# Retention, FFN and routed experts on one core: when the leading expert's w2 is split, where the one-hot matrices are made, and what stands between the logits

## The diff under test

- SP loads quarters 2 and 3 of the leading expert when the 96 dot products of groups 0 and 1 are done (s_dot), not when the second gates are.
- In the third group both quarters 0 and 1 are split in block second, quarter 2 in block gates, the high part of quarter 3 at the end of block last (after all up products, s_b). VectorE splits the low part of quarter 3 in two halves between the last group's finished tiles. GpSimd splits nothing.
- `counts_a` becomes `counts_of`; it is made also for the 12 tiles of groups 0 and 1, in the last block of the third group. VectorE reads the counts (`known_counts`) and makes the rows and 12 of the 18 one-hot matrices there (`known_rows`), in buffers of their own (18, in the place of raw quarter 1). In that block `split_down` comes before the second half's product on both engines.
- The 12 products of the first up half of tile 0 stand between the logits tiles, three behind each of four (`lead_product`).
- VectorE's queue before the loop becomes: expert_tiles, hidden_low(0), rows_low(1), expert_order, positions, transposed_low(0), slot_places, hidden_low(1), rows_low(2), last_rows (6 one-hot matrices), slots, gate(0), transposed_low(1), make_plan, wait s_plan.
- TensorE's becomes: up_half(0,1), counts, rows_transposed(1), hidden_transposed(0), tile 1's up halves, rows_transposed(2), first half of down(0), slot_products (one wait for all 18 matrices), second half of down(0), hidden_transposed(1), both up halves of tile 2, rows_transposed(3), down(1), the plan's values, hidden_transposed(2).
- SP waits for the slot products too before it loads the next expert, since its quarter 1 overwrites the one-hot matrices.

```diff
+    def split_last_low(self, dve, half):
+        n = QUARTERS - 1
+        at = slice(QW // 2 * half, QW // 2 * half + QW // 2)
+        dve.wait_ge(self.s_wh, QUARTERS)
+        ins = dve.tensor_tensor(self.whl[:, 0, n, 1, at], self.raw[n][:, at], self.whl[:, 0, n, 0, at].bitcast(F32),
+                                ALU.subtract)
+        if half:
+            ins.then_inc(self.s_wl, 1)
+    def lead_product(self, pe, n):
+        t, part = n // 3, n % 3
+        if n == 0:
+            pe.wait_ge(self.s_xl, 1)
+            pe.wait_ge(self.s_wl, 1)
+        left = (self.xTh, self.xTh, self.xTl)[part][:, P * t:P * t + P]
+        ins = pe.matmul(self.ps_h[0][:, :], left, self.whl[:, 0, 0, part == 1, 512 * t:512 * t + 512],
+                        start=(n == 0), stop=(n == 3 * KD - 1), skip_group_check=True)
...
@@ SP
-        sp.wait_ge(s_gate, GROUPS - 1)
+        sp.wait_ge(s_dot, TILES * E * 2 + 1)
...
@@ ScalarE, a block of a group
+                if closing:
+                    split_down(Fi, Fp, par, skip)
                 evacuate(Fi, par, 1, opening, skip)
                 high(Fi, par, 1, skip)
-                if not opening:
+                if not opening and not closing:
                     split_down(Fi, Fp, par, skip)
...
-                if g == GROUPS - 1 and where in ("second", "gates"):
-                    ex.split_high(act, 0, int(where == "gates"))
+                if g == GROUPS - 1 and where == "second":
+                    ex.split_high(act, 0, 0)
+                    ex.split_high(act, 0, 1)
+                if g == GROUPS - 1 and where == "gates":
+                    ex.split_high(act, 0, 2)
+                if closing:
+                    act.wait_ge(s_b, 2 * GROUPS * FB)
+                    ex.split_high(act, 0, 3)
...
@@ VectorE
+        def known_counts():
+            dve.wait_ge(ex.s_cnt_b, 1)
+            dve.tensor_copy(ex.known["cnt"][:, :, :].rearrange("p i e -> p (i e)"),
+                            ps_a[:, HALF:HALF + (KNOWN + 1) * E]).then_inc(s_read_a, 1)
+        def known_rows():
+            b = ex.known
+            dve.wait_ge(s_read_a, 3)
+            link_a(dve.tensor_tensor(b["cnt"][:, TILES:KNOWN, :], b["cnt"][:, TILES:KNOWN, :],
+                                     ex.open_a[:, :].unsqueeze(1).broadcast_to([P, KNOWN - TILES, E]), ALU.add))
+            link_a(dve.tensor_tensor(b["w"][:, :, :], b["cnt"][:, 0:KNOWN, :], onehot[:, 0:KNOWN, :], ALU.mult))
+            link_a(dve.tensor_reduce(b["rank"][:, :], b["w"][:, :, :], AX.X, ALU.add))
+            link_a(dve.tensor_copy(b["rank_i"][:, :], b["rank"][:, :]))
+            link_a(dve.tensor_scalar(b["row_i"][:, :], b["rank_i"][:, :], P - 1, None, ALU.bitwise_and))
+            link_a(dve.tensor_copy(b["row"][:, :], b["row_i"][:, :]))
+            for i in range(KNOWN):
+                dve.tensor_scalar(ex.hot[i][:, :], ex.iota[:, :], b["row"][:, i:i + 1], None,
+                                  ALU.is_equal).then_inc(ex.s_hot, 1)
...
+                if closing:
+                    known_counts()
                 low(Fi, par, 0)
...
+                if closing:
+                    split_down(Fi, Fp, par, skip)
+                    known_rows()
...
             if i > 1:
                 finish_transposed_tile(GROUPS - 1, i - 2)
+                ex.split_last_low(dve, i // 2 - 1)
...
@@ TensorE, last_group
-            last.then_inc(s_lg, 1)
+                if i == TILES + 3:
+                    last.then_inc(s_lg, 1)
+                if i >= TILES:
+                    for n in range(3 * (i - TILES), 3 * (i - TILES) + 3):
+                        ex.lead_product(pe, n)
...
@@ TensorE, a block of a group
-                if g == 1 and where == "last":
-                    counts_a(Fi)
+                if g >= 1 and where == "last":
+                    counts_of(g, Fi, ex.s_cnt_b if g == 2 else ex.s_cnt_a)
...
+                if g == GROUPS - 1 and where == "last":
+                    pe.wait_ge(s_read_a, 3)
...
@@ SP, routed experts
         sp.wait_ge(s_order, 1)
+        sp.wait_ge(s_hotused, 1)
...
@@ GpSimd, routed experts
-        pool.wait_ge(s_wl, 2)
-        ex.split_low(pool, 0, 2)
         ex.gather(pool, 2, x2_rows)
-        pool.wait_ge(s_wl, 3)
-        ex.split_low(pool, 0, 3)
...
@@ TensorE, slot_products
             pe.wait_ge(s_col, 2)
+            pe.wait_ge(s_hot, NT)
             at = LOGITS + COUNTS
             for i in range(NT):
-                pe.wait_ge(s_hot, i + 1)
...
```

More of the change, by code:

```diff
@@ L40 @@
 OPEN = 3
+KNOWN = 2 * TILES
 SLOTS = (N + OPEN * P + E * (P - 1)) // P
@@ L155, in __init__ @@
                     for n in range(QUARTERS)]
+        at_hot = self.FREE + 4 * QW
+        self.hot = [at(f"hot{i}", [P, P], at_hot + 256 * i, BF16) for i in range(NT)]
+        at_hot += 256 * NT
+        self.known = {}
+        for name, shape, dt in (("cnt", [P, KNOWN + 1, E], F32), ("w", [P, KNOWN, E], F32), ("rank", [P, KNOWN], F32),
+                                ("rank_i", [P, KNOWN], I32), ("row_i", [P, KNOWN], I32), ("row", [P, KNOWN], F32)):
+            self.known[name] = at(f"known_{name}", shape, at_hot, dt)
+            at_hot += 512
+        assert at_hot <= self.FREE + 8 * QW
         self.xg = at("xg", [P, ROW], self.FREE + 8 * QW)
@@ L176, in __init__ @@
         self.s_h = sem("s_h")
+        self.s_hot = sem("s_hot")
+        self.s_cnt_b = sem("s_cnt_b")
         self.s_passed = sem("s_passed")
@@ L890, in step @@
                 ending = where == "first" and not first
+                closing = g == GROUPS - 1 and where == "last"
                 if ending:
@@ L1192, in step @@
                     leading_places()
-                if g == GROUPS - 1 and where in ("second", "gates"):
-                    ex.split_low(dve, 0, int(where == "gates"))
+                if g == GROUPS - 1 and where == "second":
+                    ex.split_low(dve, 0, 0)
+                    ex.split_low(dve, 0, 1)
+                if g == GROUPS - 1 and where == "gates":
+                    ex.split_low(dve, 0, 2)
             over_blocks(dve, g, step)
@@ L1357, in routed_experts @@
     s_link = sem("s_link")
-    s_hot = sem("s_hot")
+    s_hot = ex.s_hot
     s_col = sem("s_col")
@@ L1408, in routed_experts @@
         ("first", [P, E], F32, "high"))}
-    hot = [r[f"hot{i}"] for i in range(4)]
     number = cst[:, C_T:C_T + E]
@@ L1476, in slots, with last_rows @@
                               ex.place[:, w, :].unsqueeze(2).broadcast_to([P, NT, ST]), ALU.mult).then_inc(s_col, 1)
-        for i in range(NT):
-            if i >= 4:
-                dve.wait_ge(s_hotused, i - 3)
-            dve.tensor_scalar(hot[i % 4][:, :], ex.iota[:, :], r["row"][:, i:i + 1], None,
+    def last_rows(dve):
+        for i in range(KNOWN, NT):
+            dve.tensor_scalar(ex.hot[i][:, :], ex.iota[:, :], r["row"][:, i:i + 1], None,
                               ALU.is_equal).then_inc(s_hot, 1)
-        dve.wait_ge(s_hotused, NT)
+    def slots(dve, link):
+        dve.wait_ge(s_hotused, 1)
         link(dve.tensor_copy(r["slot"][:, :, :].rearrange("p w t -> p (w t)"),
@@ L1678, in _ @@
         hidden_low(0)
+        ex.rows_low(dve, 1)
         expert_order(dve, link)
-        ex.rows_low(dve, 1)
+        positions(dve, link)
         transposed_low(0)
-        make_plan(dve, link)
+        slot_places(dve, link)
         hidden_low(1)
-        positions(dve, link)
         ex.rows_low(dve, 2)
+        last_rows(dve)
         slots(dve, link)
@@ L1728, in hidden_transposed, with down_half @@
                 last.then_inc(s_ht, 1)
+        def down_half(t, loads, half):
+            if half == 0:
+                wait(pe, s_y, t + 1)
+            pe.wait_ge(s_wl, QUARTERS * loads + half + 3)
+            pe.wait_ge(s_htl, 2 * t + half + 1)
+            last = products(ps_y[:, :], [(hTh[half][:, P * n:P * n + P], hTl[half][:, P * n:P * n + P])
+                                         for n in range(KD)], weights(loads, 2 + half), half == 0, half == 1)
+            if half:
+                last.then_inc(s_ymm, 1)
         def down(t, loads):
-            wait(pe, s_y, t + 1)
             for half in range(2):
-                pe.wait_ge(s_wl, QUARTERS * loads + half + 3)
-                pe.wait_ge(s_htl, 2 * t + half + 1)
-                last = products(ps_y[:, :], [(hTh[half][:, P * n:P * n + P], hTl[half][:, P * n:P * n + P])
-                                             for n in range(KD)], weights(loads, 2 + half), half == 0, half == 1)
-            last.then_inc(s_ymm, 1)
+                down_half(t, loads, half)
         def counts():
@@ L1773, in _ @@
         ex.rows_transposed(pe, 2, ident)
-        down(0, 0)
+        down_half(0, 0, 0)
+        slot_products()
+        down_half(0, 0, 1)
         hidden_transposed(1)
-        slot_products()
         pe.wait_ge(s_xl, 3)
         up_half(2, 0, 0)
+        up_half(2, 0, 1)
+        ex.rows_transposed(pe, 3, ident)
+        down(1, 0)
```

42 lines of the change are left out of this document (19 added, 23 removed).

## Where the time went without the edit

| | us |
|---|---|
| median of 3 runs | 819.63 |
| lowest, highest | 819.39, 821.56 |
| the profiled execution | 822.04 |
| its span, first to last instruction | 820.1 |
| mean granted TensorE clock of it | 0.982 |

### One profiled run, no edit

The page is one execution under the profiler, slowest core; times in us unless marked ns, Lnnn a source line. Parts: engine busy times, 40 slices in busy tenths (PEclk is TensorE's granted clock), DMA queues, the critical chain, the costliest instruction groups (busy, mean ns, idle before and its releaser), DMA issues.

```text
span 820.1 us, 15650 instructions
## 1 busy us (share of the span) xinstructions
PE 797.1 (97%) x4970; PEld 707.8 (86%) x4971; DVE 434.5 (53%) x883; ACT 232.9 (28%) x429; POOL 94.9 (12%) x134
## 2 busy tenths in 40 slices
PE   7999999999999999999999999997999999999994
PEld 4888899999999999999999999986788888888873
DVE  2566543333334688885668888836834324342220
ACT  1433332232323223222333232322123212321110
POOL 3643000000000000000000000004211211212100
PEclk9999999999999999999999999997899999999997
DMA  9996231221221221224512212232532411111100
GB/s 212 239 237 109 93 115 52 64 77 42 73 78 39 78 68 48 77 55 138 181 52 77 69 46 77 68 140 94 214 104 90 153 39 38 51 39 38 39 13 13
DMA packets 101780, 72.32 MB, mean 88 GB/s; under 512 B 46190, under 2 KB 87278, under 8 KB 101616
## 3 DMA queue, kind: packets, MB, share of 16 engines
q1 hardware_dynamic: 82256, 51.44, 23.2%
q0 software_dynamic: 4384, 16.33, 5.7%
q10 hardware_dynamic: 15104, 4.07, 2.7%
HBM read 62.61 MB, written 9.74 MB: 88 GB/s over the span
## 4 chain that ended last, share of the span: by engine, by line
PE 94%; DVE 3%; DMA 1%; issue 1%; SPq 0%; POOL 0%; ACT 0%; DVEq 0%; POOLq 0%
PE wide L1223 36%; PE bank L1703 25%; PE bank L1242 18%; PE bank L609 2%; PE bank L1727 2%; PE wide L674 2%; PE wide L641 2%; PE bank L664 1%; PE bank L581 1%; DMA qk_tail<-in_k_dram 1%; PE wide L222 1%; PE bank L586 1%; DVE r_te L1497 1%; PE wide L1254 1%; PE bank L301 1%
## 5 line engine op out<-in xcount | busy, mean ns | idle before, releaser
L1223 PE MATMUL wide<-x,wh 128*128 128x384 f32 x1136 | 289.3, 335 | 0.0
L1223 PEld LDWEIGHTS wide<-x,wh 128*128 128x128 f32 x1136 | 206.9, 188 | 6.1
L1223 PE MATMUL wide<-x,wl 128*128 128x384 f32 x568 | 190.6, 336 | 0.0
L1223 PEld LDWEIGHTS wide<-x,wl 128*128 128x128 f32 x568 | 106.6, 188 | 0.0
L1703 PE MATMUL bank<-expert_whl,xTh 128*128 (+1 forms) x304 | 100.1, 412 | 5.2 <-DVE xTl L237 5.2
L1703 PE MATMUL bank<-expert_whl,hTh 128*128 (+1 forms) x304 | 96.7, 399 | 0.0
L986 DVE TENSOR_TENSOR hid<-wide,a_sb 128x384 f32<-128x384 f32 x71 | 39.8, 561 | 103.9 <-PE wide L1223 63.6
L871 ACT ACTIVATE hh<-hid 128x384 fp32r<-128x384 f32 x72 | 37.8, 525 | 169.9 <-DVE hid L986 169.9
L1242 PE MATMUL bank<-wh,hl 128*128 128x512 f32 x216 | 85.5, 396 | 0.0
L1242 PE MATMUL bank<-wl,hh 128*128 128x512 f32 x216 | 85.3, 395 | 0.0
L1242 PE MATMUL bank<-wh,hh 128*128 128x512 f32 x216 | 84.5, 391 | 0.6 <-DVE wl L974 0.6
(11 more groups left out here) (230 smaller groups left out, 928.6 us busy)
## 6 DMA issues: line engine op xcount, KB each, us to landing
expert_raw<-in_moe_w_dram SPq DMA_DIRECT2D x12, 1024.0 KB, 6.2
raw<-in_moe_w_a_dram SPq DMA_DIRECT2D x36, 256.0 KB, 3.2
raw<-in_moe_w_b_dram SPq DMA_DIRECT2D x36, 256.0 KB, 3.7
raw<-in_moe_w_out_dram SPq DMA_DIRECT2D x36, 256.0 KB, 2.7
q_nat<-in_q_dram SPq DMA_DIRECT2D x16, 256.0 KB, 5.3
k_nat<-in_k_dram SPq DMA_DIRECT2D x28, 128.0 KB, 4.9
x_rows<-x POOLq DMA_DIRECT2D x2, 1548.0 KB, 6.7
v_nat<-in_v_dram ACTq DMA_DIRECT2D x22, 128.0 KB, 4.7
```

What stands on the lines that cost most here:

```text
L1223: last = pe.matmul(ps[:, 0:HALF], w[par][m][:, P * t:P * t + P], x[:, g, part, t, cols], start=(k0 == 0), stop=(k0 == 3 * KD - 1))
```

## Expected

TensorE, busy 97% of the span, was taken as the bound, with time winnable only where it waits or runs at a reduced clock. The terms summed to -11.6 us, taking 819.63 to 808.0, range 805.0 to 812.5.

## On the chip

Change in run time: -1.5%.

The changed kernel took **808.75 us**, median of 4 runs (808.29 to 811.63), against 820.60 us for the kernel before in the same session (4 runs, 819.39 to 823.59). The ratio is 0.9854, with an interval of 0.9831 to 0.9877: 11.85 us faster. The forecast was 808.0 with a range from 805.0 to 812.5. The profiled execution of the changed kernel took 808.59 us, with a span of 806.8; the one before took 822.04, with a span of 820.1.

What follows compares the result with a forecast made beforehand.

Steps and rivals of the forecast that it cites:

- tile 0's first 12 products, between the logits: Last group: interleaving three products behind each of four logits tiles holds the clock, 4.42 becomes 2.75 us, -1.67.
- idle before tile 1, 5.39: TensorE before tile 1: xTl ahead of the expert order cuts the idle 5.39 us to 1.3, -4.1.
- tile 1's up products: TensorE, tile 1: short pauses leave the clock alone, so 8.29 us becomes 5.5, -2.8.
- wait and slot products: Before and in the slot products: 1.3 us wait, then 0.8 unpaced; the 3.31 stretch becomes 2.1, -1.2.
- tile 2's up products: TensorE behind the slot products: the clock holds, so 7.16 us becomes 5.5, -1.67.
- gather of tile 3: Gather beside the second expert's loads: lands 5.1 us after issue, 1.7 to spare, cost nothing.
- split of quarter 3 on ScalarE: Third group's last block: 1.90 us on ScalarE ahead of finish_tile(0), 0.5 us to spare, cost taken as 0.
- rival C: Tile 3's gather lands behind all the second expert's loads, 5.5 us late: 813.5 us; chance 0.06.
- A: Clock falls behind the interleaved logits or the slot products, 1.67 us each: 809.7 or 811.4; chance 0.22.
- B: VectorE's long operations L1439 and L1497 aren't due to GpSimd, TensorE loses 2.7 us: 810.7; chance 0.06.
- D: Slower: TensorE's clock stays at 1.2 GHz from the logits to the loop, some 31 us more: 839; chance 0.02.
- E: No gain beyond noise: VectorE's chain from gates to slots is the true bound, 817 to 819.6; chance 0.02.

Runs made afterwards that it cites:

- e2: Changed kernel with xTl of tile 1 moved back behind the expert order on VectorE; 812.76 us, ratio to before 0.9883.
- e3: Changed kernel with all 18 one-hot matrices made at the late place instead of 6; 811.07 us, ratio to before 0.9874.
- g1: Changed kernel with one 128x2048 subtraction, reading and writing, added on GpSimd behind the gather of tile 2; 813.19 us, single run.
- e1: Changed kernel with the 12 products of tile 0's first up half in one block behind the logits; 808.00 us, ratio to before 0.9827.
- f3: Changed kernel with expert loads behind tile 3's gather and VectorE reordered against TensorE's remaining waits, but tile 0's first up half in one block; 807.83 us.
- g2: Changed kernel with two write-only 128x1024 memsets added on GpSimd behind the gather of tile 2; 811.38 us, single run.
- e4: Kernel before the change with only xTl of tile 1 moved ahead of the expert order, GpSimd keeping its splits; 821.07 us, ratio 0.9996.
- f4: Changed kernel with only the second expert's loads held until tile 3's gather has landed; 807.82 us, single run.

## Review

### Why the prediction was right, point by point

The time was 0.75 us above the forecast of 808.0, which started from 819.63; in the session of the result the kernel before took 820.60, and the difference is 11.85 us against 11.6. The mechanisms are those of the forecast. Step by step, in the forecast's order, with what the profile of the changed kernel has:

| step | forecast | measured |
|---|---|---|
| 13 count matmuls | +0.55 | +0.40 (0.06 and 0.34 in the chain) |
| wait for the last w_out block | -0.7 | -0.6, no such wait is left |
| tile 0's first 12 products, between the logits | -1.67 | -1.2: 3.20 instead of 4.42 |
| idle before tile 1, 5.39 | -4.1 | -4.0: a wait of 1.16 instead of 5.19 |
| tile 1's up products | -2.8 | -2.7: 5.58 instead of 8.29 |
| wait and slot products | -1.2 | -2.0: 1.34 instead of 3.31 |
| tile 2's up products | -1.67 | -1.7: clock 1.00 |
| gather of tile 3 | 0 | +0.43 |
| sum | -11.6 | -11.4 (the passage itself: -11.5) |

Tile 3's up products start at 590.66, where the forecast had 591.1.

**The parts costed at nothing.** The split of quarter 3 on ScalarE ran from 541.07 to 542.97, and finish_tile(0) started at 542.88 and was done at 543.46, after a last hid at 540.05 where I had 540.66; TensorE transposed that tile at 544.08, when it was through its 18 down products. 0.6 us were to spare, where I had worked out 0.5. The 3.5 us of VectorE in the pause of the last block ran up to 539.07, and the second hid followed 0.98 later without being late. No wait for an expert weight, for s_plan or for VectorE's product in the third group's blocks appears. The plan ended at 583.2 (forecast 584.5), the first split of the second expert started at 593.03 (forecast 593.5).

**Three terms were mis-sized.** First, "I take 5.1: 582.4, cost nothing": the gather of tile 3 landed 7.08 after its issue, and 7.2 to 7.6 in the six other traces that have it behind the loads. The 5.1 of the earlier trace rows was taken as the price beside loads, but there the gather had been issued ahead of them (570.63 and 571.22), as I noted myself under rival C; here the loads were (575.97 and 576.51). So a small piece of C did happen: 0.43 us instead of the 5.5 that it would have cost with all the loads first. The rule of the Trainium skill, DMA: Bandwidth & Descriptors, "Queues, rings and completion order", on turns between queues fits this only in so far as the gather was not held to the end of 4 MB; that its turns cost it more than 3 us, the rule left open. Second, "between 0.8 and 2.8 us, I take 0.8" for the slot products and 1.3 for the wait: the 18 products took 0.5 of TensorE's time and the wait was 0.83, as the last one-hot matrices were ready 0.7 earlier.

Third, in the term on tile 0's products, the clock behaved as assumed, but three products of 0.69 cost 0.80 each time they follow the narrow ones; that is the 0.45 that is missing from the 1.67.

The three errors are +0.43, -0.8 and +0.45 and cancel to 0.1. That the sum is met so closely is luck; that each wait and each stretch moved as forecast is not. In the plan's path the text has "1.2 after the slot products" for what is 1.3 in its own rows (588.6 to 589.9); the sum behind it uses 1.3.

**The rivals.** A, a fall of the clock, didn't happen in the changed kernel, and did behind the longer pauses of the experiments: 2.5 before tile 1 (e2), 2.8 before the slots (e3), the second of 3.0 and 1.8 (g1), and in the block forms (e1, f3). The pauses of 1.2 and 0.8 left it alone, and so did one of 1.8 before the slots in g2. B, that the long operations weren't GpSimd's, is refuted by the changed kernel (0.16 and 0.39) and more strongly by e4 and g1, in which another operation is the long one and again ends with GpSimd's. C came true in small, see above. D is refuted. E was wrong as a forecast but right about the kernel before: e4 shows that VectorE's chain, lengthened by GpSimd, was a bound only just behind the wait for xTl.

**What the sum hid.** It has a term of 4.1 for the idle time before tile 1 and names xTl's earlier place; it reads as if that place were worth it. e4 shows that the place alone brings 0.0, g1 that one GpSimd operation alone takes 5.1 back, and e2 that the place is worth 3.9 once GpSimd is silent. The forecast was right because it laid both queues side by side with both changes in; a forecast for the order alone, made term by term from the earlier trace rows, was my expectation for e4, and it missed: it took r_key as stretched but didn't follow the second split to the operation that it would meet next.

What stays open: why e1's timed median doesn't show the 1.5 us that its passage shows and that f3 shows in both. The cause that I name, the clock at the ends of the program, is argued from the traces; it wasn't tried by itself. Nor were the early split of the last w_out block and the new place of quarter 1's split measured alone.

### What to carry to other kernels

When an operation on a few elements takes microseconds, look at what GpSimd does at that moment before looking at the operation or at its place in the queue; reordering around it only hands the delay to the next operation. When TensorE is "busy 1.00" at a granted clock below 1, shorten the pause before it: here a us of pause cost up to one more in the products behind it (2.5 us cost 2.6 in e2), and sometimes nothing (g2). And when a path gets faster, compare the new order of issue of the transfers, not only their durations: a small gather issued behind large loads needs another figure than one issued ahead of them.

### What the runs showed of the hardware that was not expected

- GpSimd holds VectorE even when it only writes: two memsets of 0.97 us each kept a 128x8 tensor_scalar for 1.80 us (g2), where it takes 0.17 in the changed kernel.
- A gather of 128 rows issued just after 4 MB of loads landed after 7.1 to 7.6 us in seven traces; with the loads held back its traffic was over in 3.2 (f4).
- TensorE's products after narrow ones come dearer at full clock too: 0.79 to 0.81 for three instead of 0.69.
- TensorE can be busy without a pause and still fall to 1.2 GHz: 24 narrow logits products, 2.58 us in a row in e1, were followed by 24 products in which the clock was 0.76 on the mean, and with three full products between each eight they were not. A busy share of 1.00 in the profile is therefore no sign that the clock will hold; more than that these runs don't show.
- The whole time of one kernel moves by 3 us and more between executions (806.79 to 809.72 in e1, 818.05 to 822.62 in the kernel before), with periods at 1.2 GHz at the program's two ends that lie differently in each trace. A passage between two fixed events told more about a change of 1 to 2 us than five timed runs did.
